# Four routing groups of three chunks instead of five, with rank and slots read a step later, in a retention and mixture-of-experts kernel

## The edit

The groups (6, 7), (8, 9), (10, 11) become (6, 7, 8), (9, 10, 11). For each group, `rank` on TensorE goes from the end of the step to the next step, behind the scores of the chunk after, and `route_e` on VectorE goes to the next step behind the masks. At the end of the stage one group less is routed. The first pair of h of unit 0 is added and split inside the routing of the last group; the other three pairs follow directly on `route_e`, and the region ends and pad slots are computed behind them. A third late chunk gets a row buffer outside the region that later weights overwrite.

```diff
-GROUPS = [(0, 1, 2), (3, 4, 5), (6, 7), (8, 9), (10, 11)]
+GROUPS = [(0, 1, 2), (3, 4, 5), (6, 7, 8), (9, 10, 11)]
-SCATTERS = {6: (0, 1), 7: (2,), 9: (3, 4), 10: (5,), 11: (6, 7)}
+SCATTERS = {6: (0, 1), 7: (2,), 9: (3, 4), 10: (5,)}
+LAST = len(GROUPS) - 1
...
 # rows of chunks 9 to 11 (before: 10 and 11) in x_rows_early; y_rows1 stands before the over_ tiles
-        x0 = sb("x_rows_early", [P, EARLY_X + 2, XW], where=early_x)
+        x0 = sb("x_rows_early", [P, EARLY_X + 3, XW], where=early_x)
...
 # GpSimd, behind the steps
-            scatter_rows((8, 9))
-            scatter_rows((10, 11))
+            scatter_rows(GROUPS[LAST - 1])
+            scatter_rows(GROUPS[LAST])
             pad_rows(2)
...
 # ScalarE, behind the steps
             x_hi(0, 0)
             rows_out(NX - 1)
-            exps(4)
-            keep_row(4)
-            for i in range(PAIRS):
+            exps(LAST)
+            first_low_parts(0)
+            keep_row(LAST)
+            relu(0, 0)
+            split_hi(1, 0, 0)
+            for i in range(1, PAIRS):
                 first_low_parts(i)
                 split_hi(1, 0, i)
                 relu(0, i)
...
 # VectorE, in step m
                     masks(m + 1)
...
+                for g, ms in enumerate(GROUPS):
+                    if ms[-1] + 4 == m:
+                        route_e(g)
                 if m >= 4:
                     split_lo(0, (m - 4) // PIECES, (m - 4) % PIECES)
...
                         route_c(g)
                         route_d(g)
-                        route_e(g)
...
 # VectorE, behind the steps
-            route_c(3)
-            route_d(3)
             x_lo(0, 0)
             read_columns(0, 0)
-            route_a(4)
-            route_e(3)
-            sums(4)
-            route_b(4)
-            route_c(4)
-            route_d(4)
-            route_e(4)
+            route_e(LAST - 1)
+            route_a(LAST)
+            first_h_adds(0)
+            sums(LAST)
+            route_b(LAST)
+            h_low(0, 0)
+            route_c(LAST)
+            route_d(LAST)
+            route_e(LAST)
+            for i in range(1, PAIRS):
+                first_h_adds(i)
+                split_lo(1, 0, i - 1)
+                h_low(0, i)
+            split_lo(1, 0, PIECES - 1)
             dve.wait_ge(tot_done, 1)
             a = k.did(V.tensor_copy(tot[:, :], tot_ps))
...
-            for i in range(PAIRS):
-                first_h_adds(i)
-                split_lo(1, 0, i)
-                h_low(0, i)
             y_rows(0, 0)
...
 # TensorE, in step m
+                for g, ms in enumerate(GROUPS):
+                    if ms[-1] + 4 == m:
+                        rank(g)
                 if m:
                     rows_and_logits(m - 1)
...
                 values(m)
-                for g, ms in enumerate(GROUPS):
-                    if ms[-1] + 3 == m:
-                        rank(g)

 # TensorE, behind the steps
             x_transpose(0, 0)
-            expert_col(3)
+            rank(LAST - 1)
             rows_and_logits(NX - 1)
-            rank(3)
             up(0, range(0, 2))
-            code_rows(4)
+            code_rows(LAST)
             up(0, range(2, 4))
-            expert_col(4)
+            expert_col(LAST)
             up(0, range(4, 5))
-            rank(4)
+            rank(LAST)
             up(0, range(5, 6))
```

More of the change, by code:

```diff
@@ L134, in bass_retention_moe_kernel @@
         early_x = ExitStack()
-        x0 = sb("x_rows_early", [P, EARLY_X + 2, XW], where=early_x)
+        x0 = sb("x_rows_early", [P, EARLY_X + 3, XW], where=early_x)
         early_x.close()
         hT = sb("hT_parts", [P, KF, 2, 2 * P], fp32r)
+        y_sb = [None, sb("y_rows1", [P, DM])]
         ov_x = sb("over_tokens", [NR, 1])
@@ L161, in bass_retention_moe_kernel @@
         h_sum = sb("h_sum", [P, 2, 2, 2 * P])
-        y_sb = [sb(f"y_rows{j}", [P, DM]) for j in range(2)]
+        y_sb[0] = sb("y_rows0", [P, DM])
         even_place = ExitStack()
@@ L174, in bass_retention_moe_kernel @@
         xa = sb("attn_xT", [P, 2, HP, P], where=early)
-        x6 = sb("x_rows_late", [P, NX - 2 - EARLY_X, XW], where=early)
+        x6 = sb("x_rows_late", [P, NX - 3 - EARLY_X, XW], where=early)
         early.close()
@@ L212, in x_row @@
         def x_row(m):
-            if m >= NX - 2:
-                return x0[:, EARLY_X + m - (NX - 2), :]
+            if m >= NX - 3:
+                return x0[:, EARLY_X + m - (NX - 3), :]
             return x0[:, m, :] if m < EARLY_X else x6[:, m - EARLY_X, :]
         def x_cols(ms, col):
-            if ms[0] == NX - 2:
-                return x0[:, EARLY_X:EARLY_X + 2, col]
+            if ms[0] == NX - 3:
+                return x0[:, EARLY_X:EARLY_X + 3, col]
             t, at = (x0, ms[0]) if ms[0] < EARLY_X else (x6, ms[0] - EARLY_X)
@@ L699, in route_setup @@
                 V.tensor_copy(x0[:, 0:EARLY_X, DM + 1].bitcast(i32), token_f[:, 0:EARLY_X])
-                V.tensor_copy(x0[:, EARLY_X:, DM + 1].bitcast(i32), token_f[:, NX - 2:NX]).then_inc(tok_ready, 1)
-                V.tensor_copy(x6[:, :, DM + 1].bitcast(i32), token_f[:, EARLY_X:NX - 2]).then_inc(tok_ready, 1)
+                V.tensor_copy(x0[:, EARLY_X:, DM + 1].bitcast(i32), token_f[:, NX - 3:NX]).then_inc(tok_ready, 1)
+                V.tensor_copy(x6[:, :, DM + 1].bitcast(i32), token_f[:, EARLY_X:NX - 3]).then_inc(tok_ready, 1)
             def route_a(g):
```

## The computation

```python
# retention, B=2, H=8, S=768, D=64
for t in range(S):
    state = gamma * state + k[:, :, t] (outer) v[:, :, t]
    y[:, :, t] = scale * q[:, :, t] @ state
x = y rearranged to (B, S, 512)
# mixture of experts, E=8, F=1024
for b in range(B):
    prev_e = -1
    for s in range(S):
        fresh_e = argmax(x[b, s] @ w_gate)
        e = fresh_e if s == 0 or sigmoid(x[b, s] @ w_local) < 0.5 else prev_e
        prev_e = e
        p = softmax(x[b, s] @ w_gate)
        out[b, s] = p[e] * (relu(x[b, s] @ w1[e]) @ w2[e])
```

## The kernel as it stood

| | before |
|---|---|
| median of 3 runs | 279.42 us |
| profiled execution | 277.92 us, span 276.1 us |
| PE busy (share of the span) | 253.3 us (92%) |
| DVE busy | 194.6 us (70%) |
| ACT busy | 133.1 us (48%) |
| POOL busy | 66.4 us (24%) |
| mean granted clock of TensorE | 0.985 |
| chain that ended last | PE 58%, DVE 17%, issue 8%, ACT 8%, DMA 5% |

### One profiled run, no edit

How to read it: one execution, slowest core, us unless ns; L and a number is a source line. 1 busy time by engine, 2 the same in 40 slices (tenths; PEclk the granted TensorE clock), 3 DMA queues, 4 the chain that set the end, 5 groups by cost and what they waited for, 6 DMA issues and landing times.

```text
span 276.1 us, 4976 instructions
## 1 busy us (share of the span) xinstructions
PE 253.3 (92%) x1895; PEld 210.4 (76%) x1895; DVE 194.6 (70%) x416; ACT 133.1 (48%) x239; POOL 66.4 (24%) x65
## 2 busy tenths in 40 slices
PE   8799979988797799999999999999999999999980
PEld 3588767877694697797788779789778878978960
DVE  0433887998768388758959848878893986886650
ACT  1022435444436286267537718626753771872720
POOL 0454148474157400140140031012011002001101
PEclk9889999999999999999999999999999999999996
DMA  7999999953994475792791883578279077444000
GB/s 217 404 378 300 303 414 362 353 188 122 371 370 133 149 285 195 245 317 57 304 347 61 305 289 141 192 265 298 71 285 335 38 301 233 179 169 178 27 2 25
DMA packets 13401, 63.55 MB, mean 230 GB/s; under 512 B 2671, under 2 KB 2799, under 8 KB 11328
## 3 DMA queue, kind: packets, MB, share of 16 engines
q1 hardware_dynamic: 10096, 56.28, 56.8%
q0 software_dynamic: 3280, 6.94, 6.8%
HBM read 56.27 MB, written 11.10 MB: 244 GB/s over the span
## 4 chain that ended last, share of the span: by engine, by line
PE 58%; DVE 17%; issue 8%; ACT 8%; DMA 5%; SPq 2%; POOL 1%; POOLq 0%; ACTq 0%
PE ps L1180 17%; PE ps L1155 15%; DVE w_split L808 9%; PE ps L1157 7%; PE ps L1183 6%; DMA q_and_k_by_dim<-qkv 5%; PE ps L1040 3%; PE ps L1030 3%; ACT w_split L578 2%; PE ps L1128 2%; DVE hT_parts L847 2%; ACT hT_parts L610 2%; DVE h_sum L836 2%; PE ps L1080 2%; ACT w_split L562 1%
## 5 line engine op out<-in xcount | busy, mean ns | idle before, releaser
L808 DVE TENSOR_TENSOR w_split<-w_raw,w_split 128x1024 fp32r<-128x1024 f32 x72 | 87.7, 1234 | 13.7 <-ACT w_split L578 9.4
L1155 PE MATMUL ps<-xT_parts,w_split 128*128 128x480 f32 (+1 forms) x288 | 89.6, 371 | 2.7 <-issue 2.3
L1180 PE MATMUL ps<-w_split,hT_parts 128*128 128x512 f32 (+1 forms) x256 | 84.2, 400 | 3.5 <-ACT hT_parts L610 3.4
L1157 PE MATMUL ps<-xT_parts,w_split 128*128 128x240 f32 (+1 forms) x288 | 75.0, 260 | 0.0
L578 ACT CAST w_split<-w_raw 128x1024 fp32r<-128x1024 f32 x64 | 65.7, 1047 | 0.0
L1180 PEld LDWEIGHTS ps<-w_split,hT_parts 128*128 128x128 f32 (+1 forms) x256 | 46.6, 182 | 19.9 <-ACT hT_parts L610 8.5
L1155 PEld LDWEIGHTS ps<-xT_parts,w_split 128*128 128x128 f32 x288 | 54.0, 188 | 9.5 <-issue 2.6
L1157 PEld LDWEIGHTS ps<-xT_parts,w_split 128*128 128x128 f32 x288 | 54.5, 189 | 0.2
L499 POOL DMA_INDIRECT out<-y_rows,scatter_idx x16 | 15.4, 965 | 154.5 <-DVE y_rows L858 154.5
L1183 PE MATMUL ps<-w_split,hT_parts 128*128 128x512 f32 (+1 forms) x128 | 50.3, 393 | 0.0
L593 ACT COPY h_sum<-ps 128x240 f32<-128x240 f32 (+1 forms) x64 | 21.3, 346 | 55.8 <-PE ps L1157 55.8
(11 more groups left out here) (118 smaller groups left out, 224.4 us busy)
## 6 DMA issues: line engine op xcount, KB each, us to landing
w_raw<-w SPq DMA_DIRECT2D x16, 2048.0 KB, 9.2
q_and_k_by_dim<-qkv SPq DMA_DIRECT2D x12, 512.0 KB, 7.7
k_and_v_by_token<-qkv SPq DMA_DIRECT2D x12, 512.0 KB, 6.6
w_raw<-w SPq DMA_DIRECT2D x8, 512.0 KB, 9.0
x_rows_sorted<-x_sorted SPq DMA_DIRECT2D x9, 257.0 KB, 2.9
x_rows_sorted<-x_sorted SPq DMA_DIRECT2D x7, 224.9 KB, 3.3
x_sorted<-ident_router SPq DMA_DIRECT2D x2, 257.0 KB, 6.4
c_attn_sb<-c_attn SPq DMA_DIRECT2D x1, 512.0 KB, 5.8
```

What stands on the lines that cost most here:

```text
L808: V.tensor_tensor(ws[:, u % 2, 1, half, cols], raw[:, half, cols], ws[:, u % 2, 0, half, cols].bitcast(fp32), ALU.subtract).then_inc(w_lo[ ...
L1155: MM(to[:, 0:2 * w].rearrange("p (a t) -> p a t", a=2), ws[:, par, 0, 0, cols], xT[:, i, :, 0:w], start=(i == 0), stop=(i == KD - 1), skip ...
L1157: last = MM(to[:, 0:w], ws[:, par, 1, 0, cols], xT[:, i, 0, 0:w], start=False, stop=(i == KD - 1), skip_group_check=True)
L1180: last = MM(to, hs, ws[:, par, 0, 1, cols], start=(part == 0 and f == 0), stop=(part == 1 and f == KF - 1))
```

## Forecast, written ahead of the run

Two paths bound unit 1's start: VectorE's pairs before, its row load after. Transposes at 90.46 us less rows at 88.1 gives 2.3 us, taken as 2.0 for small new waits: 277.4 us, range 274.8 to 279.6 us.

## Measured

The edit cost 0.85% of the run time.

| | before | after |
|---|---|---|
| median of 20 runs each | 277.52 us | 280.36 us |
| ratio, 95% interval | | 1.0085 (1.0062 to 1.0109) |
| profiled execution | 277.92 us, span 276.1 us | 280.74 us, span 278.8 us |
| mean granted clock in it | 0.985 | 0.983 |
| PE and DVE busy | 253.3 and 194.6 us | 254.3 and 194.8 us |

The kernel became slower by 0.85%, some 2.4 us, where 2 us less was forecast; the time lies outside the range, whose upper end, 279.6 us, is 1.0006 of the 279.42 us it was worked out from. With more runs the kernel before has a median of 277.52 us in place of the 279.42 us of its first three, so that only the ratio and the difference bear on the forecast. The engines do nearly the same work, so something waits or runs slower. It is not the start of unit 1: its first w1 product begins at 93.14 us after and at 93.40 us before.

The account below looks back on a forecast made before the run.

Parts of the forecast that it names:

- unit 1 would start 2 us earlier: Behind the first stage and unit 0: unit 1 starts 2.0 us earlier; the eight units behind keep their work and only shift.
- The pairs path shortens by 5 us: VectorE's four pairs of h before unit 1's transposes: logits 3 us earlier, reordering another 2 to 3 us, 5 in all.
- The rows land 0.6 us earlier than before, at 88.1 us: Row load of unit 1: 3 us gained, about 1.1 and 1.3 us lost; lands at 88.1 us, releasing the transposes.
- the gain at the last logits: End of the first stage: the last logits, at 72.00 us before, come 3 us earlier.
- the 2.4 us that the forecast had put down for the h pair, the longer scan and the third scatter: Path to unit 1's rows: about 1.1 us lost to h pair and longer scan, 1.3 us to a third scatter.
- The waits of 3.5 us for the one-hots and 1.0 us for the expert row go: TensorE's first-stage waits, 3.5 us before `rank` and 1.0 us for an expert row, go; part returns for masks and splits.
- If the logits come only 0.5 us earlier, the load lands at 90.6 us and the kernel takes 280.5 us: The other side: VectorE sets the first stage's pace, rows land at 90.6 us, kernel about 280.5 us, no faster.
- weights of unit 2 held back by the late pad rows: In the no-gain case, later pad rows hold back the weights of unit 2 by another 1 us.

## Looking back

### Why the prediction was wrong

The forecast was that unit 1 would start 2 us earlier and nothing behind it would change. In the profiled executions unit 1 started 0.26 us earlier and took 2.52 us longer. So the forecast of 2 us less misses by 1.7 us at the start of unit 1, which was a matter of size, and by 2.5 us in a term that it did not have.

**The main cause, left out of the sum: the clock of TensorE falls in a gap that the change opens.** With one pair of h inside the routing and the pad slots behind, unit 0's w2 products end at 87.25 us, 3.6 us earlier than before (90.86 us). The rows of unit 1 are not there until 90.38 us. TensorE stands idle for 3.13 us, its granted clock falls from 1.00 to 0.50 (2.4 to 1.2 GHz) and stays there from about 92 to 98.5 us, and the w1 products of unit 1 take 0.61 us a pair in place of 0.33. Unit 1 became 2.52 us longer (22.78 us against 20.26), about the measured loss of 2.4 us. With 14 products that nobody reads in the gap the clock stayed at 1.00, unit 1 took 20.27 us, and the kernel 277.36 us, ratio 0.9999 to the kernel before, against 1.0085. With the pair and the pad slots back in their old order there was no gap to fill, unit 1 took 20.25 us, and the ratio was 1.0003. So shortening a path that had stopped being the last one was no neutral act: it took away the work that had kept TensorE busy. The kernel's own source had a sign of this: the kernel before already opens with 18 products that nobody reads, around its first scores. The Trainium skill, page "TensorE: Matmul & The Clock Gate", section "HAM oscillation — how this bites in real kernels", describes a wait for DMA between batches of products after which the next batch starts at the lower clock; the trace agrees, with its 3.13 us wait and the 0.50 in unit 1's w1 products behind it.

**"The pairs path shortens by 5 us": about right.** VectorE's last part of h ends at 84.61 us after and 88.75 us before, 4.1 us earlier. The forecast also saw rightly that the row load would release unit 1. It stopped there, and valued the idle time in front of the load at nothing.

**"The rows land 0.6 us earlier than before, at 88.1 us": sized wrongly.** They landed at 90.4 us. The term that failed is the gain at the last logits: they start at 71.26 us, 0.7 us earlier than before (72.00) in place of 3. From there to the issue of the last scatter it takes 10.9 us, against 9.35 before; these 1.6 us more are less than the 2.4 us that the forecast had put down for the h pair, the longer scan and the third scatter. A term put at nothing added to it: the load behind the last scatter is issued 5.25 us after it, where before it took 4.58. The sum counted the load's own landing well (2.8 us before, 2.9 after).

**"The waits of 3.5 us for the one-hots and 1.0 us for the expert row go": they went, and others came.** In 34 to 72 us after the change TensorE waits (total us, times, longest; 0.4 us for the expert row follow at 77 us):

```profile
PE ps L1098 <- DVE keep_and_code L742: 3.0, 2, 2.2
PE ps L1038 <- DMA q_and_k_by_dim<-qkv: 1.6, 2, 0.9
PE ps L1048 <- ACT attn_xT L535: 0.7, 1, 0.7
PE ps L1136 <- DMA x_rows_sorted<-x_sorted: 0.3, 1, 0.3
```

That is 5.6 us, against 3.5, 1.0, 1.0 (codes) and 0.6 (q and k) before. The longest, 2.2 us for the codes, is behind the 128x3 operation of VectorE that lasted 2.40 us, from 45.72 to 48.12 us, while GpSimd's two products ran until 48.09 us. In 34 to 66 us six operations of some 0.17 us were stretched after the change, to 7.2 us together; before it four, to 3.3 us together, and one weight split by 0.9 us. By these rows the change lost 2.7 us more to it than the kernel before (6.2 against 3.5 us of stretching). The Trainium skill, page "SBUF — State Buffer", section "SBUF: two separate sides", says that GpSimd and VectorE, in some of its modes or with two inputs in SBUF, take turns at one pair of ports, which the first of them to start keeps for its whole instruction. The trace agrees in that VectorE's operation and GpSimd's product end 0.03 us apart. But the 2.40 us reach over two GpSimd products, of which the first starts 0.06 us behind VectorE's operation, where a scatter of GpSimd had just ended: one whole instruction doesn't account for them. With GpSimd's products cut in four, the small operations fell to about 0.4 us (one lasted 1.05 us), so the length of a GpSimd instruction has a part in them. But no time came back (ratio 1.0083 in the changed kernel with the filling products and the cut, 1.004 in the kernel before with the cut), and in these executions GpSimd's work took longer and its scatters came later. How much of the missing 2.3 us of the logits is due to the stretching is open.

**"If the logits come only 0.5 us earlier, the load lands at 90.6 us and the kernel takes 280.5 us": the rows right, the reason for the time wrong.** This was the way to no gain that the forecast named. The logits came 0.7 us earlier and the rows landed at 90.4 us. It set the kernel 1.1 us above the 279.42 us then known; measured were 2.8 us above 277.52 us. It charged 1 us to weights of unit 2 held back by the late pad rows. Their load was issued at 94.11 us, before the change at 94.37: nothing was held. That it came near the measured 280.36 us is luck.

**Left open.** With rank and slots back in the step of the one-hots and all else changed, the ratio was 1.001 (0.9966 to 1.0054), with executions of 276.0 us at a mean granted clock of 0.992 and of 279.0 us at 0.975 to 0.981. It fits the main cause, but doesn't tell what the later rank costs by itself. Its profiled execution, the longest of ten (280.18 us), fell to the lower clock behind a wait of only 1.23 us for the rows, so how short a gap would have been harmless isn't known either. Of the 21 other executions of the changed kernel, 15 had a mean granted clock of 0.969 to 0.977, under the 0.983 of the profiled one: they had more time at the lower level, and no trace shows where. A low stretch in the first 24 us, as the profiled execution of the kernel before has it (0.93), would be 0.006 of the mean, as an estimate. The change without its clock loss, with the 14 products in the gap, is worth 0.0% (0.9961 to 1.0037), not the 0.7% forecast.

### What to carry to other kernels

Before you shorten the path that feeds an engine, look at what would release it next, and how long it would then stand: a gap in TensorE's work of about 3 us cost 2.5 us more in the unit behind it here, though the unit started no later, and in the longest execution of a variant a gap of 1.2 us cost 1.6 us. Where such a gap can't be closed, either leave the slower order in place or put products that nobody reads into it, and look at the granted clock by stretches, since its mean over the span (0.985 and 0.983 here) shows nothing. And a wait that a reordering removes is a gain only if the engine that it waited for has time to spare: here 6.1 us of waits before the logits became 5.6 us of mostly other waits.

### What the runs showed of the hardware

- The clock didn't fall in the gap at once, but 1 to 2 us behind its end: the wait ends at 90.38 us and the stretch 90 to 93 us still has 0.79. It came back at about 98.5 us, with TensorE working without a pause since 93.14 us. With rank and slots back in the step of the one-hots, in the longest of ten executions, waits of 1.23 us in front of the transposes of unit 1 and 1.51 us behind them were followed by a stretch at 0.58. With the last logits put ahead of the transposes of unit 0, TensorE had 1.59 us of work in 72 to 75 us, and its clock was 0.50 in 78 to 81 us.
- A VectorE operation of 0.17 us can last 2.40 us while two GpSimd products of 1.31 and 1.08 us run one behind the other. GpSimd's products are stretched as well: next to a weight split whole ones took up to 2.02 us in place of 1.04, and in four pieces up to 2.75 us, where four pieces take 1.70 us otherwise.
